# A new layout of the prologue: ten pairs of weight tiles split beside block 0, and block 0's attention every three fold steps

**Profiler page.** One profiled execution on the slowest core, in us unless ns is written; L12 is line 12 of the kernel. 1 busy time (PEld: TensorE's weight loads), 2 busy tenths in 40 slices (PEclk: granted clock), 3 DMA queues, 4 the chain that ended last, 5 costly groups with the idle time before them and its releaser, 6 DMA issues.

```text
span 1421.2 us, 21286 instructions
## 1 busy us (share of the span) xinstructions
PE 1404.8 (99%) x8256; PEld 1152.1 (81%) x8256; DVE 987.1 (69%) x1620; ACT 717.0 (50%) x1166; POOL 0.3 (0%) x5
## 2 busy tenths in 40 slices
PE   6999999999999999999999999999999999999998
PEld 5778888888888888888888888888888888888887
DVE  7777666676876767767677543367878878767775
ACT  5677756666767667676666554230202020144442
POOL 0000000000000000000000000000000000000000
PEclk9999999999999999999999999999999999999999
DMA  7721202222424223223322265552534434977773
GB/s 289 244 91 46 75 23 75 96 108 80 149 83 148 104 82 134 112 97 121 117 105 97 80 251 193 178 173 96 191 113 152 160 118 163 327 274 255 249 249 128
DMA packets 91221, 206.92 MB, mean 146 GB/s; under 512 B 8944, under 2 KB 10992, under 8 KB 90352
## 3 DMA queue, kind: packets, MB, share of 16 engines
q1 hardware_dynamic: 86640, 195.07, 38.9%
q10 hardware_dynamic: 4480, 10.49, 2.1%
HBM read 121.63 MB, written 83.89 MB: 145 GB/s over the span
## 4 chain that ended last, share of the span: by engine, by line
PE 97%; DVE 1%; DMA 1%; ACT 1%; issue 0%; DVEq 0%; SPq 0%
PE banks L678 32%; PE banks L679 31%; PE banks L680 31%; PE banks L737 2%; PE banks L718 1%; DMA raw<-w_out 0%; DVE weights L1259 0%; DMA raw<-w 0%; ACT L1010 0%; DVE stats L1288 0%; ACT weights L949 0%; ACT r_buf L1010 0%; DVE g_buf L1380 0%; DVE stats L1299 0%; DVE weights L1267 0%
## 5 line engine op out<-in xcount | busy, mean ns | idle before, releaser
L678 PE MATMUL banks<-x_parts,weights 128*128 128x512 f32 x868 | 342.1, 394 | 1.5 <-DVE g_buf L1380 1.4
L680 PE MATMUL banks<-x_parts,weights 128*128 128x512 f32 x868 | 338.1, 390 | 0.0
L679 PE MATMUL banks<-x_parts,weights 128*128 128x512 f32 x868 | 338.0, 389 | 0.0
L678 PE MATMUL banks<-hidden_parts,weights 128*128 128x512 f32 x692 | 269.3, 389 | 0.1
L679 PE MATMUL banks<-hidden_parts,weights 128*128 128x512 f32 x692 | 269.2, 389 | 0.0
L680 PE MATMUL banks<-hidden_parts,weights 128*128 128x512 f32 x692 | 269.2, 389 | 0.0
L678 PEld LDWEIGHTS banks<-x_parts,weights 128*128 128x128 f32 x868 | 162.9, 188 | 39.3 <-DVE g_buf L1380 2.3
L680 PEld LDWEIGHTS banks<-x_parts,weights 128*128 128x128 f32 x868 | 163.0, 188 | 34.1
L679 PEld LDWEIGHTS banks<-x_parts,weights 128*128 128x128 f32 x868 | 163.0, 188 | 32.6
L1380 DVE TENSOR_TENSOR g_buf<-r_buf,banks 128x512 f32<-128x512 f32 x144 | 99.0, 688 | 94.0 <-ACT r_buf L1010 91.8
L678 PEld LDWEIGHTS banks<-hidden_parts,weights 128*128 128x128 f32 x692 | 129.9, 188 | 27.6 <-issue 0.5
(11 more groups left out here) (132 smaller groups left out, 1669.3 us busy)
## 6 DMA issues: line engine op xcount, KB each, us to landing
ready_weights<-ready_unit SPq DMA_DIRECT2D x48, 512.0 KB, 2.7
kq_buf<-kq SPq DMA_DIRECT2D x34, 512.0 KB, 4.3
weights<-ready_weights SPq DMA_DIRECT2D x32, 512.0 KB, 3.2
x_raw<-u_ops SPq DMA_DIRECT2D x56, 256.0 KB, 3.4
raw<-u_ops SPq DMA_DIRECT2D x56, 256.0 KB, 3.8
x_raw<-x_ops SPq DMA_DIRECT2D x19, 512.0 KB, 4.1
v_buf<-vT SPq DMA_DIRECT2D x34, 256.0 KB, 3.6
weights<-ready_weights ACTq DMA_DIRECT2D x16, 512.0 KB, 6.8
```

The lines of the kernel that those rows point to most:

```text
L678: nc.tensor.matmul(out, w_h, x_h, start=first, stop=False)
L679: nc.tensor.matmul(out, w_h, x_l, start=False, stop=False)
L680: return nc.tensor.matmul(out, w_l, x_h, start=False, stop=last)
```

**Starting point.**

| what | value |
|---|---|
| time, median of 3 runs | 1423.71 us (1423.26 to 1423.9) |
| the profiled execution's own time | 1423.01 us |
| span of its profile | 1421.2 us |
| TensorE (PE) busy | 1404.8 us, 99% |
| VectorE (DVE) busy | 987.1 us, 69% |
| ScalarE (ACT) busy | 717.0 us, 50% |
| granted TensorE clock in all of 40 slices | 9 tenths or more |

**Reference program.**

```python
def _attn_ref(q, k, v):                       # B 8, H 8, S 576, D 64, chunk 64
    scores = scale * np.matmul(q_c, k_c.transpose(0, 1, 2, 4, 3))
    scores = scores - np.max(scores, axis=-1, keepdims=True)
    attn = np.exp(scores)
    attn = attn / (np.sum(attn, axis=-1, keepdims=True) + 1e-09)
    out = np.matmul(attn, v_c)
...
    h = x @ w_in                              # 512 -> 2048
    g = h * np.cos(h)
    x = g @ w_out                             # 2048 -> 512
...
    a = x @ w1                                # 512 -> 1024
    b = x @ w2
    h = a * b @ w3                            # 1024 -> 1024
    return h @ w_out2                         # 1024 -> 512
```

**Change tried.** It gives each pair of weight tiles a place of its own. `FIRST_PAIRS` (w3 pair 0 and the four pairs of w_out2) are split ahead of the fold steps, and 13 pairs at the steps that `STEP_PAIRS` names, some steps having none. The last ten pairs (w_in 4 to 7, w_out 2 to 7) are split two tiles at a time beside the tiles f of block 0 that `TILE_PAIRS` names, from f = 2 on. The pair w3 1, which both kernels split sixth, stands ahead of the first exponentials on ScalarE and of the first shift on VectorE. Scores of the four pairs of heads are taken at steps 1, 4, 7 and 10, transposes two steps later and attended values four steps after the scores. VectorE splits a step's weights at the head of the step, ahead of its attention work; before, it split them at the end of the step. Two pairs of weights load ahead of the first keys and queries, and the later loads are interleaved anew. The computation is the same.

```diff
--- before.py
+++ after.py
@@ -51,9 +51,15 @@
 TWO_PI = 2.0 * math.pi
 
 
-STREAM = ([("w3", 0)] + [("w_out2", i) for i in range(F2 // 2)]
-          + [step for i in range(1, F2) for step in (("w3", i), ("w_in", i - 1))] + [("w_in", F2 - 1)]
-          + [("w_out", i) for i in range(F1 // 2)])
+
+
+FIRST_PAIRS = [("w3", 0)] + [("w_out2", i) for i in range(F2 // 2)]
+STEP_PAIRS = {0: [("w3", 1)], 1: [("w_in", 0)], 2: [("w3", 2)], 4: [("w3", 3)], 5: [("w_in", 1)], 6: [("w3", 4)],
+              7: [("w_in", 2)], 8: [("w3", 5)], 10: [("w3", 6)], 12: [("w3", 7)],
+              13: [("w_in", 3), ("w_out", 0)], 14: [("w_out", 1)]}
+TILE_PAIRS = {2: ("w_in", 4), 3: ("w_out", 2), 4: ("w_in", 5), 5: ("w_out", 3), 6: ("w_in", 6), 7: ("w_out", 4), 8: ("w_in", 7),
+              9: ("w_out", 5), 11: ("w_out", 6), 13: ("w_out", 7)}
+STREAM = FIRST_PAIRS + [pair for pairs in STEP_PAIRS.values() for pair in pairs] + list(TILE_PAIRS.values())
 RING = 8
 STREAMED = 2 * len(STREAM)
 
@@ -64,7 +70,7 @@
 
 FOLD_STEPS = 2 * F2
 SBUF_BASE = 16512
-SCORES_AT, TRANSPOSES_AT, ATTEND_AT = (0, 1, 6, 8), (3, 4, 9, 11), (5, 7, 11, 13)
+SCORES_AT, TRANSPOSES_AT, ATTEND_AT = (1, 4, 7, 10), (3, 6, 9, 12), (5, 8, 11, 14)
 
 
 
@@ -131,6 +137,11 @@
 
 FOLD_AT = {A11: (0, 2), A12: (4, 6), A21: (28, 30), A22: (12, 14), S1: (16, 18), S2: (20, 22), S3: (24, 26),
            S4: (1, 3)}
+
+
+def tiles(pair):
+
+    return 2 * STREAM.index(pair), 2 * STREAM.index(pair) + 1
 
 
 def place(weight, c):
@@ -570,33 +581,38 @@
                         sp.dma_start(y_out(1, m, 2 * pair + 1), y21[m]).then_inc(y21_stored, 16)
 
 
+            load_pairs(0, 2)
             load_kq(0, 0)
-            load_pairs(0, 3)
+            load_pairs(2, 5)
             load_kq(0, 1)
-            load_pairs(3, 5)
+            load_pairs(5, 6)
             load_v(0, 0)
-            load_pairs(5, 6)
+            load_pairs(6, 8)
             load_v(0, 1)
-            load_pairs(6, 7)
+            load_pairs(8, 10)
+
             load_kq(0, 2)
-            load_pairs(7, 9)
+            load_pairs(10, 12)
             load_kq(0, 3)
-
-            load_pairs(9, 15)
+            load_pairs(12, 13)
             load_v(0, 2)
-            load_pairs(15, 18)
+            load_pairs(13, 16)
             load_v(0, 3)
-            load_pairs(18, 20)
+            load_pairs(16, 17)
             load_kq(1, 0)
-            load_pairs(20, 23)
+            load_pairs(17, 21)
             load_v(1, 0)
-
+            load_pairs(21, 22)
+            load_kq(1, 1)
+            load_pairs(22, 23)
+            load_v(1, 1)
             load_pairs(23, 24)
-            for j in range(1, PAIRS):
-                load_kq(1, j)
-                load_pairs(22 + 2 * j, 24 + 2 * j if j < PAIRS - 1 else 28)
-                load_v(1, j)
-
+            load_kq(1, 2)
+            load_pairs(24, 27)
+            load_v(1, 2)
+            load_kq(1, 3)
+            load_pairs(27, 28)
+            load_v(1, 3)
             load_kq(2, 0)
             for t in range(1, LAST):
                 first_stage(t)
@@ -811,8 +827,6 @@
                     if step == ATTEND_AT[j]:
                         attend(0, j)
                     if step == SCORES_AT[j]:
-                        if j == 0:
-                            score_waits(0, j)
                         scores(0, j)
 
 
@@ -1071,8 +1085,9 @@
                     if is0(t) and f == 0:
 
                         fold_copy(F2 - 1)
-                    if is0(t) and 3 <= f < F1 - 1:
-                        weight_hi(place("w_out", f + 1))
+                    if is0(t) and f in TILE_PAIRS:
+                        for n in tiles(TILE_PAIRS[f]):
+                            weight_hi(n)
                     if is0(t) and f == 1:
                         fold_store(F2 - 1)
                     cosine(t, f)
@@ -1098,17 +1113,16 @@
                     act.wait_ge(x2_stored, 16 * KT)
 
 
-            for n in range(place("w3", 2)):
+            for n in range(2 * len(FIRST_PAIRS)):
                 weight_hi(n)
-            exponentials(0, 0)
             for step in range(FOLD_STEPS):
-                for n in range(place("w3", 2) + 2 * step, place("w3", 2) + 2 * step + 2):
-                    if STREAM[n // 2][0] == "w3":
-
-                        positive(act, fold_mm, step + 2 + n % 2 - W3_RING + 1)
-                    weight_hi(n)
+                for pair in STEP_PAIRS.get(step, []):
+                    for n in tiles(pair):
+                        if pair[0] == "w3":
+                            positive(act, fold_mm, 2 * pair[1] + n % 2 - W3_RING + 1)
+                        weight_hi(n)
                 for j in range(PAIRS):
-                    if step == SCORES_AT[j] and j > 0:
+                    if step == SCORES_AT[j]:
                         exponentials(0, j)
                     if step == ATTEND_AT[j]:
                         copy_attn(0, j)
@@ -1120,9 +1134,6 @@
                         fold_copy(step // 2 - 1)
                     else:
                         fold_store(step // 2 - 1)
-            for n in range(place("w_out", 2), place("w_out", 4)):
-                weight_hi(n)
-
             act.wait_ge(const_ready, 1)
             first_mlp(0)
             first_mlp(1)
@@ -1339,12 +1350,14 @@
                     x_lo_tile(n, k)
 
 
-            for n in range(place("w3", 2)):
+            for n in range(2 * len(FIRST_PAIRS)):
                 weight_lo(n)
-            shift(0, 0)
             for step in range(FOLD_STEPS):
+                for pair in STEP_PAIRS.get(step, []):
+                    for n in tiles(pair):
+                        weight_lo(n)
                 for j in range(PAIRS):
-                    if step == SCORES_AT[j] and j > 0:
+                    if step == SCORES_AT[j]:
                         shift(0, j)
                     if step == SCORES_AT[j] + 1:
                         normalise(0, j)
@@ -1354,10 +1367,6 @@
                             transpose_others(0, j, e)
                     if step == ATTEND_AT[j] + 1:
                         x_lo_tile(0, j)
-                for n in range(place("w3", 2) + 2 * step, place("w3", 2) + 2 * step + 2):
-                    weight_lo(n)
-            for n in range(place("w_out", 2), place("w_out", 4)):
-                weight_lo(n)
 
             def reduce_angle(t, f):
                 h = hid[:, f % 2, :]
@@ -1425,8 +1434,9 @@
                     if f in transposed:
                         transpose_blocks(*transposed[f])
                         transpose_others(*transposed[f], 0)
-                    if is0(t) and 3 <= f < F1 - 1:
-                        weight_lo(place("w_out", f + 1))
+                    if is0(t) and f in TILE_PAIRS:
+                        for n in tiles(TILE_PAIRS[f]):
+                            weight_lo(n)
                     if parity and f in UNIT_AT:
 
                         group_unit_lo(t, UNIT_AT[f])
```

**Outcome.** The kernel needs nearly the same time, 0.17% more.

| | before | changed |
|---|---|---|
| time, median of 20 runs each | 1423.28 us (1422.98 to 1423.9) | 1425.8 us (1425.42 to 1426.33) |
| ratio to before, 95% interval | 1 | 1.0017 (1.0012 to 1.0023) |
| span of the profile | 1421.2 us | 1424.2 us |
| PE, DVE, ACT busy | 1404.8, 987.1, 717.0 us | 1405.5, 987.4, 716.1 us |

The change costs about 2.5 us. The engines do the same work, and most of the loss is idle time of TensorE: over the two spans it grew from 16.4 to 18.7 us. (The two profiled executions are 3.0 us apart.)

A forecast was written before the change was run, and what follows sets the result against it. The prediction took TensorE, busy 99% of the span, to bound the kernel. Its terms, -1.3 - 2.8 + 2.0 + 1.2 = -0.9 us, gave 1422.8 us, range 1419.0 to 1426.3.

The forecast's parts named there:

- the start: First fold matmul, behind a 3.53 us wait for weight tiles: should begin about 1.3 us earlier, with keys and queries loading later.
- three waits for VectorE in the fold: Later fold waits of TensorE for VectorE, 0.44, 1.53 and 0.80 us: claimed to go, 2.77 us together.
- new waits ahead of attend matmuls in the fold: Before steps 5 and 8: weights wait for a ScalarE cast behind the exponential, delaying probabilities; estimated 2.0 us of TensorE waits.
- new waits in block 0: Block 0, TensorE without slack at h tile 3: the pair added at tile 2 adds some 1.2 us.
- Tile 2 of block 0: The pair added there puts 1.29 us of VectorE work ahead of the last transposes, some 1.2 us on the path.
- Later tiles have slack: Later tiles of block 0 were said to have slack, since ScalarE waits 2.10 us for TensorE at tile 8.
- The way to the other side: Cast wait at every heads pair, block 0 short through tile 5: about 6 us, not 3.2; 1426 us or more; slower 0.17.

**Why the prediction was wrong.**

The prediction was 1422.8 us, a gain of 0.9 us: 4.1 us of waits taken away and 3.2 us of new ones. The change cost 2.5 us. The main cause of the measured outcome is the place that the change gives weight splits in VectorE's order: ahead of a step's attention work in the fold, and between the transposes in block 0. With the fold's weights put back behind the attention work alone the kernel took 1421.97 us, against 1425.8 us of the changed kernel; with the pairs of tiles 2 and 9 of block 0 moved alone it took 1424.07 us; with both it took 1419.58 us, 0.9970 of the kernel before (0.9959 to 0.9981).

Term by term, with the idle time of TensorE in the two traces up to 130 us:

| term of the sum | predicted, us | in the traces, us |
|---|---|---|
| the start | -1.3 | -0.43, and a second wait for weights of +0.32 |
| three waits for VectorE in the fold | -2.8 | -2.77 |
| new waits ahead of attend matmuls in the fold | +2.0 | +3.63 |
| new waits in block 0 | +1.2 | +1.71 |
| sum | -0.9 | +2.46 |

The same matmul was 2.80 us later by then, so 0.34 us of that are not in these waits.

- **The new waits in the fold were named rightly and sized too small. This is the step that failed.** The prediction saw that a step's weights now wait for a cast that stands behind the exponential (1.21 us once in the kernel before) and put 2.0 us at two attend matmuls. It was 1.41 + 1.53 + 0.69 = 3.63 us at three: the one before step 14, and with it the fourth pair of heads, was left out. On the way to these probabilities VectorE was idle for 5.16 us. The 2.0 us were not worked out from the times at which the two engines reach those matmuls. Such a wait is the time when VectorE has the probabilities ready less the time when TensorE wants them, so it grows by whatever TensorE gains ahead of it: TensorE was 2.29 us ahead of the kernel before at fold step 4, and 0.92 us behind after the last of the three waits. With the fold's weights put back alone all three waits went. The Trainium skill, "TensorE: Matmul & The Clock Gate", table of specifications, has VectorE's queue as strictly first in, first out. The trace agrees: VectorE stood idle until 21.16 us ahead of a weight split, while the normalisation behind that split had its exponentials from 20.62 us on.
- **The waits taken away were real.** The prediction took off 2.77 us for three waits for VectorE. The two for weights (0.44 and 1.53 us) went; the third, 0.80 us for probabilities, stood at the very matmul that now waits 1.41 us, and is counted in the 3.63 us. With both costs taken out it went too, and the kernel took 3.87 us less than the kernel before, close to the 4.1 us that the prediction took off in all. So the failure lies in the costs more than in the gains.
- **The start was worth less idle time than it moved the fold.** The prediction gave it 1.3 us, and the fold did begin 1.56 us earlier (7.60 against 9.16 us). But before, TensorE had run the first scores at 4.50 us, while it had nothing else to do; its idle time at the start fell only from 4.50 + 3.53 = 8.03 us to 7.60 us. In the changed kernel all four sets of scores stand between fold steps. One set more costs about 0.7 us there: at 22.25 us a fold matmul starts, the next one at 23.19 us in place of 0.23 us later. The sum left the scores out. With the starting order put back alone the kernel took 1427.35 us: TensorE was level with the changed kernel by fold step 4 all the same in its trace, and what went on from there was that VectorE's chain had begun 0.76 us later.
- **Tile 2 of block 0 was right.** Predicted 1.2 us for the pair ahead of the last transposes; 1.20 us was measured between h tiles 3 and 4.
- **"Later tiles have slack" was wrong once.** The same pattern, a pair at a tile with transposes, cost 0.68 us at tile 9 and nothing at tile 6. A wait of 2.10 us of ScalarE for TensorE at tile 8 was read as slack of the whole block. It is one tile's slack: in the changed kernel the same wait was 1.03 us at tile 8, and at tile 9 neither kernel has one.
- **The way to the other side** had about 6 us of new waits and 1426 us or more, from the cast behind the exponential at every pair of heads. That was the right mechanism: the new waits were 0.32 + 3.63 + 1.71 = 5.66 us, and the time 1425.8 us. It expected block 0 to be short of slack through tile 5, where it was so at tiles 2 and 9 only. A slower kernel had a chance of 0.17.

What stays open is how much of the time the earlier weight load is worth, since the kernel with the starting order put back and the changed kernel have overlapping intervals (1.0016 to 1.0036 and 1.0012 to 1.0023 of the kernel before).

**What to carry to other kernels.**

Don't price a new wait by itself: follow both engines to the place where one waits for the other, and take the difference of their times there. A wait taken away upstream of that place makes it longer. And when a change starts an engine's main work earlier, look at what filled the time before that start; it now stands somewhere else. In an engine that works through its program in order, put work whose input is ready into the gap between a step of a chain and the answer from another engine, and not work whose input stands behind that same answer. A split, copy or other side job costs nothing where its consumer comes later than it (tile 6 here), and up to its full length where it stands between an operation and a consumer that is already waiting (tile 2).

**What the runs showed of the hardware.**

At its start TensorE ran at the pace of its lower clock: successive 128x512 matmuls began 0.43 us apart (512 columns in 0.43 us, 1.2 GHz) and 0.23 us apart later, although the profile gives the granted clock of 0 to 14 us as 1.00. So the granted clock of the profile does not show this stretch; the distance between matmuls does. The earlier start bought matmuls at the slower pace: two rows of TensorE's timeline in the changed kernel from that stretch and two later ones.

```profile
8.17 0.63 PE L695 MATMUL banks<-weights 128*128 128x512 f32 x1
8.59 0.63 PE L696 MATMUL banks<-weights 128*128 128x512 f32 x1
...
15.65 0.39 PE L694 MATMUL banks<-weights 128*128 128x512 f32 x1
15.88 0.40 PE L695 MATMUL banks<-weights 128*128 128x512 f32 x1
```

In the kernel before the pace changed at about 13.6 us, after a start at 9.16 us; in the changed one at about 13.1 us, after a start at 7.60 us. So a start 1.56 us earlier had the faster pace only some 0.5 us earlier. Of the 1.56 us, 0.63 us were left at fold step 1 (14.14 against 14.77 us), and only 0.32 us of what was lost was a wait. The Trainium skill, "TensorE: Matmul & The Clock Gate", section "Part 1: The HAM clock gate (the "warmup" mystery)", says that the array starts throttled and that activity releases it. The two paces in the trace agree.

The lower clock came back once. In the kernel with the starting order put back, TensorE waited 2.23 us until 27.75 us, ran three 128x512 matmuls and the attend matmuls, and then eight matmuls 0.43 us apart; there the profile does show it, with a granted clock of 0.50 from 30 to 32 us and 1.00 from 33 us on. The waits of 1.41 and 1.53 us in the changed kernel were followed by no such stretch.

```profile
27.75 0.47 PE L694 MATMUL banks<-weights 128*128 128x512 f32 x1 [2.23 <-DVE probs_t_buf L1340]
...
29.66 0.63 PE L695 MATMUL banks<-weights 128*128 128x512 f32 x1
30.08 0.63 PE L696 MATMUL banks<-weights 128*128 128x512 f32 x1
```
